# Attention before an MLP and experts: loads tied to the count of finished scores, a new order on VectorE, more zero products and a later second up product

### Which function is being tuned?

```python
# attention: batch 2, heads 8, seq 768, head_dim 64; block 32, window 16
k_sum = k.reshape(B, H, nb, block, D).max(axis=3)
v_sum = v.reshape(B, H, nb, block, D).mean(axis=3)
scores_l = scale * np.matmul(q, k.transpose(0, 1, 3, 2))       # kept where |i - j| < 16
scores_s = scale * np.einsum('bhsd,bhnd->bhsn', q, k_sum) + np.log(block)
scores_all = np.concatenate([masked scores_l, scores_s], axis=-1)
a = np.exp(scores_all - max);  a = a / (sum(a) + 1e-09)
x = np.matmul(a, np.concatenate([v, v_sum], axis=2))
# MLP: 512 -> 2048 -> 512
h = x @ w_in
x = np.where(h > 0.0, h, np.exp(np.minimum(h, 0.0)) - 1.0) @ w_out
# experts: 8 of 512 -> 1024 -> 512, one for each token
e = argmax(x @ w_gate);  out = prob[e] * sigmoid(x @ w_output_gate)[e] * (np.maximum(x @ w1[e], 0.0) @ w2[e])
```

### What was edited?

On SyncE the loads of the second batch's keys, queries and values and the first two weight chunks wait, each for a count of finished score units (`s_psum`), and stand in another order. On VectorE the maxima of unit i come ahead of the sums of unit i-1, and the output copy comes ahead of the scaling of the maxima. `WARM` goes from 20 to 32. The second up product is made after unit step 26 instead of 25.

```diff
--- before.py
+++ after.py
@@ -316,13 +316,13 @@
         OUT0_AT = 20
         KSUM_AT = {2: (0, 2), 3: (0, 3), 8: (1, 0), 9: (1, 1), 13: (1, 2), 14: (1, 3)}
         MEANS_AT = {2: 0, 6: 1, 12: 2, 18: 3}
-        WARM = 20
+        WARM = 32
         ACT_COPIES = 3
         VM_DIRECT = (1, 1, 1, 1)
         POOL_BEHIND = 4
         TURN_BEHIND, AV_BEHIND = 3, 4
         FIRST_CHAIN = UNITS + 1
-        FIRST_UP = {UNITS - 1: 0, UNITS + 1: 1}
+        FIRST_UP = {UNITS - 1: 0, UNITS + 2: 1}
         XSPLIT_F = {8: 0, 9: 1, 10: 2, 11: 3}
         LAST = NG * FC
 
@@ -381,20 +381,29 @@
             for u in range(UPP, 2 * UPP):
                 load_v(u)
             load_q(1, 1)
+            sp.wait_ge(s_psum, 4)
             load_k(1, 0)
+            sp.wait_ge(s_psum, 5)
             load_k(1, 1)
+            load_v(2 * UPP)
+            sp.wait_ge(s_psum, 6)
             load_q(2, 0)
-            for c in range(2):
-                load_w(c)
-            for u in range(2 * UPP, 2 * UPP + 3):
-                load_v(u)
+            load_v(2 * UPP + 1)
+            sp.wait_ge(s_psum, 7)
+            load_v(2 * UPP + 2)
             share_means(1)
+            sp.wait_ge(s_psum, 8)
+            load_w(0)
             load_v(2 * UPP + 3)
+            sp.wait_ge(s_psum, 9)
+            load_w(1)
             load_k(1, 2)
+            load_v(2 * UPP + 4)
+            sp.wait_ge(s_psum, 10)
             load_k(1, 3)
-            load_v(2 * UPP + 4)
+            load_v(2 * UPP + 5)
+            sp.wait_ge(s_psum, 11)
             load_q(2, 1)
-            load_v(2 * UPP + 5)
             load_q(3, 0)
             for u in range(3 * UPP, 3 * UPP + 3):
                 load_v(u)
@@ -1275,16 +1284,15 @@
                                          in1=HB[F % 2][:, :], op0=ALU.add, op1=ALU.max).then_inc(g_full, 1)
 
             for i in range(UNITS + AV_BEHIND):
+                if i < UNITS:
+                    maxima(i)
+                if 0 <= i - AV_BEHIND - 1 < UNITS:
+                    keep_x(i - AV_BEHIND - 1)
+                if i < UNITS:
+                    scale_max(i)
                 if 0 <= i - 1 < UNITS:
                     add_eps(i - 1)
-                if i < UNITS:
-                    maxima(i)
-                if 0 <= i - 1 < UNITS:
                     invert(i - 1)
-                if i < UNITS:
-                    scale_max(i)
-                if 0 <= i - AV_BEHIND - 1 < UNITS:
-                    keep_x(i - AV_BEHIND - 1)
                 if i == FIRST_CHAIN + 1:
                     activate(0)
                 if 0 <= i - 1 < UNITS:
```

### What does the profiler show before the change?

How to read it: one execution, slowest core, us unless ns; L and a number is a source line. 1 busy time by engine, 2 the same in 40 slices (tenths; PEclk the granted TensorE clock), 3 DMA queues, 4 the chain that set the end, 5 groups by cost and what they waited for, 6 DMA issues and landing times.

```text
span 561.7 us, 10237 instructions
## 1 busy us (share of the span) xinstructions
PE 540.9 (96%) x3349; PEld 441.9 (79%) x3350; DVE 259.8 (46%) x576; ACT 260.0 (46%) x567; POOL 94.8 (17%) x191
## 2 busy tenths in 40 slices
PE   6889999999999999999999999999999999999996
PEld 6778877888888778888877877777778888887785
DVE  4756765445533113532321344559588222227821
ACT  2767985465634333442433333552287222227711
POOL 2638870000000000030000023003111211211101
PEclk9979999999999999999999999999999999999999
DMA  8684232323200000030000036404499411115400
GB/s 252 202 266 126 99 104 75 101 88 110 79 1 1 0 1 0 2 76 1 0 1 0 1 69 211 175 1 98 160 405 341 150 39 39 37 56 203 159 0 25
DMA packets 23834, 52.70 MB, mean 94 GB/s; under 512 B 3567, under 2 KB 3903, under 8 KB 23792
## 3 DMA queue, kind: packets, MB, share of 16 engines
q1 hardware_dynamic: 20720, 45.00, 25.6%
q0 software_dynamic: 3072, 7.15, 3.8%
HBM read 44.80 MB, written 7.14 MB: 92 GB/s over the span
## 4 chain that ended last, share of the span: by engine, by line
PE 74%; DVE 6%; ACT 6%; DMA 5%; issue 5%; POOL 1%; SPq 1%; DVEq 0%; POOLq 0%; ACTq 0%
PE bank L639 70%; DMA xg<-x_rows,gidx 2%; ACT bank L983 2%; PE bank L864 1%; DVE wexp L1210 1%; DMA qd<-in_q 1%; PE bank L831 1%; ACT wexp L976 1%; PE bank L674 1%; DMA vW<-in_v 1%; PE bank L762 1%; POOL token_of_place L565 1%; DMA token_of_place<-tok_id,place 1%; SPq L347 1%; DVE maxr L1223 1%
## 5 line engine op out<-in xcount | busy, mean ns | idle before, releaser
L639 PE MATMUL bank<-x_hl,win_hi 128*128 128x512 f32 x384 | 119.2, 391 | 0.0
L1274 DVE SCALAR_TENSOR_TENSOR hexp<-hexp,bank 128x512 f32<-128x512 f32 x48 | 33.0, 687 | 142.2 <-ACT hexp L1032 142.2
L1030 ACT ACTIVATE hexp<-bank 128x512 f32<-128x512 f32 x48 | 28.8, 600 | 127.4 <-PE bank L639 127.4
L639 PEld LDWEIGHTS bank<-x_hl,win_hi 128*128 128x128 f32 x384 | 72.0, 188 | 16.5
L639 PE MATMUL bank<-wout_hi,g_hi 128*128 128x512 f32 x192 | 77.5, 404 | 0.7 <-issue 0.7
L639 PE MATMUL bank<-wout_lo,g_hi 128*128 128x512 f32 x192 | 75.9, 395 | 0.0
L639 PE MATMUL bank<-wexp,xs_hi 128*128 (+1 forms) x240 | 74.7, 392 | 1.0 <-DVE wexp L1210 1.0
L639 PE MATMUL bank<-wout_hi,g_lo 128*128 128x512 f32 x192 | 75.4, 395 | 0.0
L639 PE MATMUL bank<-x_hl,win_lo 128*128 128x512 f32 x192 | 75.3, 392 | 0.0
L565 POOL DMA_INDIRECT token_of_place<-tok_id,place x12 | 13.0, 1082 | 282.9 <-issue 162.1
L639 PE MATMUL bank<-wexp,hs_hi 128*128 (+1 forms) x240 | 59.8, 400 | 0.4 <-DVE wexp L1210 0.4
(11 more groups left out here) (187 smaller groups left out, 737.1 us busy)
## 6 DMA issues: line engine op xcount, KB each, us to landing
estage<-in_w SPq DMA_DIRECT2D x40, 512.0 KB, 5.6
vW<-in_v SPq DMA_DIRECT2D x24, 192.0 KB, 4.2
stage<-in_w_in SPq DMA_DIRECT2D x16, 256.0 KB, 2.8
stage<-in_w_out SPq DMA_DIRECT2D x16, 256.0 KB, 2.6
kT<-in_k SPq DMA_DIRECT2D x8, 400.0 KB, 5.8
qd<-in_q SPq DMA_DIRECT2D x8, 384.0 KB, 5.8
x_rows<-xrow SPq DMA_DIRECT2D x2, 1026.0 KB
x_rows<-xrow_last SPq DMA_DIRECT2D x1, 1026.0 KB
```

The lines of the kernel that those rows point to most:

```text
L639: return pe.matmul(o, l, r, start=start, stop=stop, skip_group_check=True)
L1030: act.activation(hexp[:, F % 2, :], HB[F % 2][:, :], ACT.Relu, scale=-1.0).then_inc(h_neg, 1)
L1274: dve.scalar_tensor_tensor(out=hexp[:, F % 2, :], in0=hexp[:, F % 2, :], scalar=-1.0, in1=HB[F % 2][:, :], op0=ALU.add, op1=ALU.max).then_ ...
```

### How long did it take before?

| | |
|---|---|
| time, median of 3 runs | 562.11 us (561.24 to 562.15) |
| the profiled execution, its own time | 563.47 us |
| its span in the profile | 561.7 us |
| TensorE busy | 540.9 us, 96% |
| VectorE busy | 259.8 us, 46% |
| ScalarE busy | 260.0 us, 46% |
| GpSimd busy | 94.8 us, 17% |
| mean granted TensorE clock | 0.99 |
| first down product starts | 89.84 us |

### What did the forecast say?

TensorE was taken to bound the kernel behind attention, so an earlier first down product moves the end. Gains of 0.8, 1.2 and 1, 1.5 and 0.6 sum to 5.1 us, taken as 4.6 for overlap: 557.5 us, range 554.0 to 561.0.

### Did it help?

Change in run time: -0.61%.

The changed kernel takes 557.97 us (median of 20 runs) against 561.6 us of the kernel before, measured beside it. The ratio is 0.9939, 95% interval 0.9923 to 0.9956: 3.4 us faster.

A forecast was written before the change was run, and what follows sets the result against it.

The forecast's parts named there:

- Two other terms: Start: twelve more zero products, net 0.8 us; load burst: held loads, 1.2 us of stall and 1 us of clock.
- VectorE's order: Steady units, 59.79 to 78 us: maxima no longer wait for the exponentials before them, output copy comes earlier; 1.5 us.
- Zero products: Start: twelve more delay the first scores about 0.9 us, but two score groups off the low clock return 1.7; net 0.8.
- Held loads: Load burst until 32.5 us: only 512 KB of weights really leave it; 1.2 us off the stall, 1 us for the clock.
- The tail: Around the last value products: the second up product fills idle of 0.27 and 0.69 us; 0.6 us gained.

### Why the prediction came near, with the wrong terms in it

The kernel became 3.4 us faster (ratio 0.9939, interval 0.9923 to 0.9956), the way and about the size that was forecast (4.6 us). The main cause is the new order on VectorE: put alone into the kernel before, it gave the whole 3.4 us. The forecast had given it 1.5 of its 5.1 us. Two other terms, 3.0 us together, came to nothing. So the size came near partly by luck: one term too small and two too large made up for each other.

**VectorE's order: right mechanism, half the size.** The prediction gave it 1.5 us, from TensorE's short waits in the later units. Put alone into the kernel before, the order gave ratio 0.9939 (0.9907 to 0.9970), the same as the whole change; taken out of the changed kernel, 0.9983 (0.9961 to 1.0004) was left. The mechanism is seen on VectorE. In the kernel before it first waits for ScalarE's exponentials of the unit ahead, then sums them, and only then takes the maxima that ScalarE needs for its next exponentials:

```profile
19.64 0.16 DVE L1231 TENSOR_REDUCE psum_e<-psum_r 128x4 f32<-128x8 f32 x1 [0.78 <-ACT bank L983]
19.71 0.65 DVE L1223 TENSOR_REDUCE maxr<-bank 128x4 f32<-128x480 f32 x1
20.28 0.17 DVE L1235 RECIPROCAL rinv<-psum_e 128x4 f32<-128x4 f32 x1
20.39 0.17 DVE L1227 TENSOR_SCALAR nmax<-maxr 128x4 f32<-128x4 f32 x1
```

With the new order alone the timeline of VectorE reads so:

```profile
20.75 0.65 DVE L1223 TENSOR_REDUCE maxr<-bank 128x4 f32<-128x480 f32 x1
21.32 0.41 DVE L1249 COPY xT<-bank 128x256 f32<-128x256 f32 x1
21.65 0.16 DVE L1227 TENSOR_SCALAR nmax<-maxr 128x4 f32<-128x4 f32 x1
21.72 0.15 DVE L1231 TENSOR_REDUCE psum_e<-psum_r 128x4 f32<-128x8 f32 x1
21.91 0.18 DVE L1235 RECIPROCAL rinv<-psum_e 128x4 f32<-128x4 f32 x1
```

The maxima no longer stand behind a wait for ScalarE, and the output copy runs in the time between the maxima and their scaling. Between 50 and 75 us VectorE waited 7.5 us for ScalarE ahead of its sums in the kernel before; with the order alone that wait is not in the list. In the single profiles two stretches are shorter. From the scores of unit 0 to those of unit 6 all four kernels with the old order take 13.25 to 13.66 us and all seven with the new one 11.87 to 12.21 us, at least 1.0 us less. From the scores of unit 15 to the first down product the kernel before takes 35.19 us and the one with the order alone 33.39 us. How much of this 1.8 us is the order's is not settled, as the kernel before with 32 zero products and the old order takes 33.79 us there; with the late up product the order is worth 1.1 us in this stretch (32.69 against 33.79 us). The forecast missed the first stretch altogether, because it priced the order from waits behind 59 us only.

**Zero products: the step failed.** The forecast was that twelve more of them hold the clock up and give back a net 0.8 us. Alone in the kernel before they gave 0.9994 (0.9972 to 1.0017). The low clock from 12.5 to 15 us was read off one profile; the three other profiles with 20 zero products at their old size have a clock of 1.00 there. Yet taking the twelve out of the changed kernel, with its held loads, cost the whole gain (1.0004, 0.9979 to 1.0029). What counts there isn't the time that they keep TensorE busy: with the last twelve cut down to 8 columns, all 32 were done after 7.54 us instead of 9.82, little later than 20 full ones (at 9.24 against 8.92 us), and the kernel was still at 0.9915 (0.9882 to 0.9949). What is left is their number. Counted from the first zero product, which is two matmul records, TensorE stops for nothing that the profile shows at two places of its program: behind record 341 (342 in two profiles) and behind record 585. 24 more records move the first place off a transposition and in among the value means. That this shift is how the twelve products save the time beside the held loads is argued and not shown: with the old order on VectorE, two kernels with 32 zero products still stopped at the first place, for 1.03 and 1.89 us.

**Held loads: the step failed.** In the kernel before, TensorE stands idle for 2.48 us at 28 us, inside a transposition, with the granted clock at 0.50 behind it. The forecast took 2.2 us off this, in stall and clock, by holding loads back until enough scores were finished. With the loads as they were and all else changed, the kernel was at 0.9940 (0.9916 to 0.9963): they are worth nothing. In the profiles the stop was not removed but exchanged. Where TensorE waits little at record 341 it comes early to record 585 and stops there: 0.85 us (put down to a load of values) and then 2.38 us in the changed kernel, 1.03 and 3.14 us with the 32 zero products alone, against 2.48 and 0.86 us before, and 2.40 us and none with the order alone. It is not a fixed sum: with the old loads, and with the last twelve zero products cut down, 1.7 and 1.8 us of waits for values stand ahead of record 341 and no stop behind 585. From the scores of unit 6 to those of unit 15 the changed kernel took 29.4 us and the one with the order alone 29.8 us.

**With 20 zero products the order's gain was lost again, probably to the held loads.** The new order alone was at 0.9939 (0.9907 to 0.9970); the same with held loads and the late up product at 1.0004 (0.9979 to 1.0029), and the intervals don't meet. The late up product made the last stretch shorter (32.4 to 32.8 us in all five profiles that have it with the new order, 33.4 us in the two that have the old place), so the loads are the likely part, but they were not run alone with the order. A variant of that kernel with longer zero products shows both stops in one execution, 1.22 and 1.90 us, and 33.14 us from unit 6 to unit 15. That this is what most of its executions do is an argument from one profile and not shown.

**The tail: right in the profile, not to be seen in the time.** The forecast was that the second up product, made one step later, fills idle time ahead of the first down product and gives 0.6 us. With it back in its old place the last stretch was 0.74 us longer (33.43 against 32.69 us), and the kernel's time the same (0.9939).

**What the stop is.** Whether a full DMA causes it is not settled. The second stop of the kernel before, 47.39 to 48.25 us, fell where the DMA share is 0.04, and without the loads of the second batch's keys and queries the first stop was still 2.39 us, though there the DMA was full up to 28 us. What all stops agree in is a packet of the DMA queue for instructions. In the kernel before, the queues from 28.2 to 30.6 us, inside the stop, show it (packets, MB, share):

```profile
q8 instruction: 1, 0.02, 3.1%
```

Resolved to 0.05 us, that packet starts at 28.20 and TensorE goes on at 30.63; with the order alone 25.45 and 27.72; with the old order in the changed kernel 25.75 and 28.39; with fewer loads 26.25 and 28.84. In all 13 stops of over 0.4 us in the eleven profiles TensorE goes on 2.3 to 2.9 us behind the start of such a packet, whether it began to idle 2.4 us behind that start or 0.5 us ahead of it. In the nine cases in which no stop shows behind record 341 or 585, TensorE came to the next record 2.9 to 6.0 us behind the packet, and once 2.2. So what differs is how early the packet starts: in the changed kernel it is at 23.55 us, 3.3 us before TensorE comes to record 342, and the wait of 0.85 us there is put down to a load of values. The Trainium skill, Runtime: NRT & Kernel Launch, section Instruction fetch mechanics, says that the sequencer fetches its instructions in 16 KiB blocks of 256 by its own DMA queue and that crossing a block is mostly hidden. The trace agrees in the sizes: 25 packets of that queue moved 0.41 MB, 16 KB each, and between the two stops lie 244 matmul records with as many weight loads, 488 instructions, a little under two such blocks before waits are counted; a third packet, at 33.10 us, starts between the two stops of the kernel before and has no stop behind it. If the stops are such fetches, the hiding failed here for 0.46 to 3.14 us. That they are fits all of this and was not tried by itself; what sets the start of the packet stays open.

### What carries over to other kernels?

In a ring of engines, put the step that another engine waits for ahead of the step that waits for that engine, and fill the latency between two dependent short steps with work that is ready: on VectorE the two together were worth 3.4 us without one instruction less; they were not tried apart. Take parts of a combined change out one by one and also put them in alone: here taking twelve zero products out of the changed kernel cost the whole gain, and adding them to the kernel before gave none. When a stop is put down to nothing that the profile shows, count the engine's instructions up to it in two versions before blaming the work or the traffic around it.

### What of the hardware was unexpected

TensorE's stops behind its matmul records 341 or 342 and 585, counted from the first zero product, stayed at that count while the work at the place changed. In the kernel before, the granted clock fell from 1.00 to 0.50 (1.2 GHz) within the stop of 2.48 us and stayed there behind it, and the next score group took 1.90 us instead of 1.05. The Trainium skill, TensorE: Matmul & The Clock Gate, section Part 1: The HAM clock gate, says that the throttled state is the default and that activity releases it; the fall in the idle time agrees.

The start of attention is not as fixed as one profile makes it look. In the five kernels with 32 full zero products, 38 to 47 of their records ran in the stretch from 5 to 10 us, and the first scores started between 10.35 and 11.36 us. In the fastest of these starts, with the second up product in its old place, 16 records took 3.29 us in the first 5 us, 0.21 us each, and 47 took 5.00 us in the next 5, 0.11 us each, though the granted clock of both stretches reads 1.00.
